# A scan attention with two mixtures behind it: attention without GpSimd, x in HBM between attention and feed-forward

## The chip, the cores and the metric

One core of one Trainium2 chip runs the whole kernel. The metric is the device time of that core in microseconds. The kernel before takes 3093.04 us (median of three runs, 3090.97 to 3093.88).

## What is computed

```python
for t in range(S):                       # S = 768, for each of 4 x 8 heads of 48
    new_re = ar * S_re - ai * S_im       # a is first scaled by min(|a|, 0.999) / (|a| + 1e-6)
    new_im = ar * S_im + ai * S_re
    S_re, S_im = new_re + k[t] (outer) v[t], new_im
    y[t] = q[t] @ S_re
x = _moe_ref(y as 3072 x 384)            # h = x @ w_in; g = cubic(h) / (1 + |b0||h| + |b1|h^2); g @ w_out
out = _moe2_ref(x)                       # eight experts, weights balanced by 8 Sinkhorn steps
```

## The kernel before

There are three stages. **Attention** goes over eight units (a batch and four of its eight heads; u = 0 to 7). Its natural part (`natural(u)`) holds 24 time steps of 48 elements on each of 128 partitions, 1152 a partition: it normalises a (squares, a root by Ln and Exp, a correction), makes the decay of each step in M2, forms running complex products within groups of six steps, across four groups and across 32 segments (two small TensorE transposes for the latter), rotates the phases by them and multiplies q and k with the phases into QP and KP, both in the tile QK. Its transposed part (`unit(u)`) turns M2, QP and KP by 18 groups of four TensorE transposes (L301) into MT, QT and KT with 96 partitions and 3072 columns. Then it goes through eight levels (0, 1, 2, 4, 8, 16, 32, 64) in two halves: at each, TensorE multiplies blocks of K and Q (L318, L331), VectorE scales the later halves of Q by products of decays (L386, `update`), and GpSimd scales the earlier halves of K by them and makes the next level's products, the totals (L660). For levels up to 16 a predicated copy takes the blocks into blk (L526), for 32 and 64 ScalarE copies them to AT. AT shares its place with MT and is cleared by ScalarE. At the end of a unit TensorE turns K back by chunks of 128 steps (L344), multiplies with V (L354) for the chunk states, VectorE adds these up, and TensorE makes y from AT, V, Q and the states (L369, L371). ScalarE takes y's high part (`yh`), VectorE the rest (`yl`).

The order of the work on each engine is written out by generators: `woven(unit(u), natural(u + 1))` takes one step of the unit and then as many natural steps of the next unit as `WEAVE` says for that step. All engines use the same list, so that their orders agree. The engines meet by semaphores alone. In the old order the 18 groups of transposes stand at the start of the unit, whose component copies VectorE and ScalarE take in turn, in six banks of PSUM.

**SyncE** issues all loads (`load_natural`, `load_v`) and moves y from `yh` and `yl` into `xh` and `xl` in SBUF, 10 transfers a unit (L748), with 128 rows of x each. `U` holds totals, K chunks, states and y at different times.

**Feed-forward** takes x in six tiles of 512 tokens. Each weight is split in a high and a low part, and each product takes three matmuls (L817 to L819). The weights come in 16 pieces of 384 KB (`load_piece`, L142 and L145) that ScalarE and VectorE split (`split`, L896 and L855) into two places in turn; w_gate is loaded behind piece 3, and ScalarE waits for it before its first step. **Experts** follow, sixteen half experts by six tiles.

## Time and profile before

The profiled execution took 3089.83 us; its span is 3087.9 us.

| What | us |
|---|---|
| Profiled execution, span | 3089.83, 3087.9 |
| Runs | 3093.04 (3090.97 to 3093.88) |
| TensorE busy | 2469.7 |
| VectorE busy | 1801.7 |
| ScalarE busy | 867.2 |
| GpSimd busy | 798.6 |
| Attention | 0 to 1013 |
| Feed-forward | 1013 to about 1452 |
| Experts | about 1452 to 3088 |

Read the busy time of each engine by stage: TensorE's large share is that of the two later stages, VectorE's and GpSimd's lie mostly in attention. The granted clock of TensorE is 2.4 GHz where the profile says 1.00 and 1.2 GHz where it says 0.50.

### The profile page before, as it was taken

To read this page: it belongs to the slowest core of one execution; us is meant where nothing else is said; L and a number is where in the kernel's file an instruction comes from. 1 tells how busy PE (TensorE), PEld (TensorE's weight loads), DVE (VectorE), ACT (ScalarE), POOL (GpSimd) and SP (SyncE) were. 2 spreads that over 40 slices of the span, in tenths; PEclk is the share of its full clock that TensorE was granted. 3 is DMA by queue.
4 is the path that set the end of the run, shared out by engine and by line. 5 is a ranking of instruction groups with operands and counts; after the bars stand their busy time and mean duration, and the time that the engine had idled before them with its cause. 6 is when DMAs were issued, how large, how long until landed. Compare 5 with 4: busy or idle time off the path is not lost.

```text
span 3087.9 us, 50395 instructions
## 1 busy us (share of the span) xinstructions
PE 2469.7 (80%) x22046; PEld 2190.5 (71%) x22046; DVE 1801.7 (58%) x2486; ACT 867.2 (28%) x1341; POOL 798.6 (26%) x471
## 2 busy tenths in 40 slices
PE   0353452443546899998999999999999999999999
PEld 0353352443535688875798988998989989898898
DVE  7989889888896798885533333333333333333333
ACT  1221221212212798896111111111111111111111
POOL 2645636646456366564000000000000000000000
PEclk9565665655656899999999999999999999999999
DMA  1020220201201300001000000000000000000001
GB/s 41 32 55 1 55 55 2 56 22 35 55 1 36 87 1 1 1 1 41 21 1 21 21 21 18 3 21 21 21 1 21 21 21 1 21 21 21 1 4 58
DMA packets 58251, 72.62 MB, mean 24 GB/s; under 512 B 28080, under 2 KB 44720, under 8 KB 58032
## 3 DMA queue, kind: packets, MB, share of 16 engines
q1 hardware_dynamic: 58032, 69.40, 7.7%
q8 instruction: 174, 2.85, 0.4%
q14 instruction: 45, 0.37, 0.0%
HBM read 55.23 MB, written 4.72 MB: 19 GB/s over the span
## 4 chain that ended last, share of the span: by engine, by line
PE 64%; ACT 1%; DVE 1%; issue 1%; POOL 0%; DMA 0%; SPq 0%; ACTq 0%; POOLq 0%
PE bank L817 21%; PE bank L819 21%; PE bank L818 21%; POOL gl L954 0%; PE bank L354 0%; ACT xh L901 0%; PE bank L331 0%; SPq L748 0%; ACT uq L923 0%; DMA entry<-in_moe_w_in 0%; ACT gh L940 0%; ACT bank L931 0%; PE bank L344 0%; DVE colv L1070 0%; DVE Hl L1090 0%
## 5 line engine op out<-in xcount | busy, mean ns | idle before, releaser
L1128 ACT ACTIVATE Hh<-bank 128x512 fp32r<-128x512 f32 x384 | 229.6, 598 | 1330.9 <-PE bank L819 1330.9
L1090 DVE SCALAR_TENSOR_TENSOR Hl<-bank,Hh 128x512 fp32r<-128x512 f32 x384 | 265.4, 691 | 536.1 <-ACT Hh L1128 535.8
L1096 DVE SCALAR_TENSOR_TENSOR acc<-bank,Pw,acc 128x384 f32<-128x384 f32 x384 | 237.0, 617 | 507.3 <-PE bank L819 507.3
L817 PE MATMUL bank<-W2h,Hh 128*128 128x384 f32 x1536 | 514.5, 335 | 0.0
L819 PE MATMUL bank<-W2h,Hl 128*128 128x384 f32 x1536 | 514.1, 335 | 0.0
L818 PE MATMUL bank<-W2l,Hh 128*128 128x384 f32 x1536 | 513.6, 334 | 0.0
L817 PE MATMUL bank<-xh,W1h 128*128 128x512 f32 x1152 | 457.1, 397 | 0.6 <-issue 0.6
L819 PE MATMUL bank<-xh,W1l 128*128 128x512 f32 x1152 | 457.1, 397 | 0.0
L818 PE MATMUL bank<-xl,W1h 128*128 128x512 f32 x1152 | 456.6, 396 | 0.0
L318 PE MATMUL bank<-QT,KT 96*32 96x32 f32 x9216 | 142.0, 236 | 321.7 <-issue 128.4
L318 PEld LDWEIGHTS bank<-QT,KT 96*32 96x32 f32 x9216 | 129.5, 149 | 335.1 <-issue 141.7
L817 PEld LDWEIGHTS bank<-W2h,Hh 128*128 128x128 f32 x1536 | 288.4, 188 | 3.6
L818 PEld LDWEIGHTS bank<-W2l,Hh 128*128 128x128 f32 x1536 | 288.4, 188 | 3.5
L819 PEld LDWEIGHTS bank<-W2h,Hl 128*128 128x128 f32 x1536 | 288.3, 188 | 0.0
L819 PEld LDWEIGHTS bank<-xh,W1l 128*128 128x128 f32 x1152 | 217.2, 188 | 52.1
L817 PEld LDWEIGHTS bank<-xh,W1h 128*128 128x128 f32 x1152 | 217.3, 189 | 48.9 <-issue 0.6
L818 PEld LDWEIGHTS bank<-xl,W1h 128*128 128x128 f32 x1152 | 217.2, 189 | 48.7
L660 POOL TENSOR_TENSOR KT<-KT,U 96x768 f32<-96x768 f32 x96 | 195.8, 2040 | 146.0 <-PE bank L331 71.3
L948 POOL TENSOR_TENSOR uq<-uq,ab 128x512 f32<-128x512 f32 x96 | 124.9, 1301 | 140.1 <-PE bank L819 57.8
L386 DVE TENSOR_TENSOR QT<-QT,U 96x768 f32<-96x768 f32 x96 | 131.9, 1374 | 25.0 <-DVE entry L386 4.9
L954 POOL TENSOR_TENSOR gl<-p,gh 128x512 fp32r<-128x512 f32 x96 | 126.5, 1318 | 49.5 <-ACT gh L940 49.5
L581 ACT COPY MT<-bank 32x384 f32<-32x384 f32 (+2 forms) x88 | 44.1, 501 | 318.3 <-PE bank L331 217.8
(145 smaller groups left out, 3861.1 us busy)
## 6 DMA issues: line engine op xcount, KB each, us to landing
W1r<-in_moe_w SPq DMA_DIRECT2D x16, 768.0 KB, 4.6
W2r<-in_moe_w SPq DMA_DIRECT2D x16, 768.0 KB, 6.3
entry<-in_a_re SPq DMA_DIRECT2D x8, 576.0 KB, 3.9
entry<-in_a_im SPq DMA_DIRECT2D x8, 576.0 KB, 5.5
entry<-in_q SPq DMA_DIRECT2D x8, 576.0 KB, 5.0
K<-in_k SPq DMA_DIRECT2D x8, 576.0 KB, 6.1
Vs<-in_v SPq DMA_DIRECT2D x8, 576.0 KB, 9.1
out<-acc SPq DMA_DIRECT2D x6, 768.0 KB, 3.6
```

The costliest lines, as they stand in the source:

```text
L318: ins = pe.matmul(bank[nb % 6][j * SUB:(j + 1) * SUB, n * SUB:(n + 1) * SUB], KT[:, s0:s0 + SUB], QT[:, s0:s0 + SUB], start=True, stop=Tru ...
L386: ve.tensor_tensor(out, a, b, op).then_inc(V.sem, V.tick(*name))
L581: ac.copy(out, x).then_inc(A.sem, A.tick(*name))
L660: po.tensor_tensor(out, a, b, op).then_inc(G.sem, G.tick(*name))
L817: pe.matmul(out, ah, bh, start=first, stop=False)
L818: pe.matmul(out, ah, bl, start=False, stop=False)
L819: return pe.matmul(out, al, bh, start=False, stop=last)
L948: po.tensor_tensor(uq_b[:, f % 2, :], uq_b[:, f % 2, :], ab_b[:, f % 2, :], ALU.mult).then_inc(G.sem, G.tick("q", f))
L954: po.tensor_tensor(gl_b[:, f % 2, :], p_b[:, f % RING, :], gh_b[:, f % 2, :].bitcast(F32), ALU.subtract).then_inc(G.sem, G.tick("g_low", f))
L1090: ve.scalar_tensor_tensor(out=Hl[hb][:, f, :], in0=bank[f][:, :], scalar=0.0, in1=Hh[hb][:, f, :].bitcast(F32), op0=ALU.max, op1=ALU.subtr ...
L1096: ve.scalar_tensor_tensor(out=row, in0=bank[4 + t][:, 0:D], scalar=Pw[:, n * PT + t, e:e + 1], in1=row, op0=ALU.mult, op1=ALU.add).then_in ...
L1128: ac.activation(Hh[hb][:, f, :], bank[f][:, :], ACT.Relu).then_inc(A.sem, A.tick("hidden_high", u, n, f))
```

## The change

GpSimd does nothing in attention. Its K scaling becomes part of VectorE's instruction: K and Q of a unit lie in one tensor `KQ`, and one instruction scales 768 columns of each, through an access pattern with the two places as one of its dimensions. The totals of a unit are made on VectorE behind the last scaling of the unit before. The normalisation of a is written with fewer passes: ScalarE adds the square of the root and the linear correction. The passes on im, the rotation and the products with k move to VectorE.

There are two tensors KQ, used in turn by units, and AT, the totals, DEC, the states, K chunks and y have places of their own; AT is cleared once at the start. All 18 component copies go to ScalarE, through two banks that they share with the K chunks. The decay transposes of the next unit stand in its natural part, those of q and k behind the unit's last scaling and K chunks. Blocks have three banks, sums two.

x goes to a tensor in HBM: four stores a unit instead of ten moves. A tile of 512 tokens is loaded from it by two transfers; tile 0 during attention, tiles 1 to 3 at the start of feed-forward ahead of the third weight piece, 4 and 5 behind the fifth and the seventh. The raw expert weights lie where a, q and the pieces lay. The values and the three-matmul products of the later stages are unchanged. The diff, cut:

```diff
+NUDGE, LARGE = 1e-9, 4e18
...
-WEAVE = (0, 0, 0, 0, 0, 0, 3, 1, 1, 0, 2, 2, 2, 0, 2, 1, 2, 1, 1, 3, 2, 3, 2, 0, 0, 1, 2, 1, 4, 3, 1, 1, 2, 2, 2, 2, 1, 0)
+WEAVE = (2, 2, 2, 2, 2, 2, 2, 2, 2, 2, 2, 2, 2, 2, 1, 0, 1, 1, 1, 1)
...
+    x_store = nc.dram_tensor("x_store", (2, D, NTOK), F32, kind="Internal").ap()
+    x_first = sb(ctx, "x_first", [P, 2, KD, TT], F32R)
...
+    def load_x(n):
+
+        sp.wait_ge(L_x.sem, L_x.at("x", ((n + 1) * TT - 1) // S * 2 + 1))
+        for i in range(2):
+            sp.dma_start(x_tile(n)[:, i, :, :].bitcast(F32), x_store[i].rearrange("(k p) t -> p k t", p=P)[:, :, n * TT:(n + 1) * TT]).then_inc(
+                L_tile.sem, L_tile.tick("x tile", n))
+
+    def x_tile(n):
+        return x_first if n == 0 else x_rest[:, NTT - 1 - n, :, :, :]
...
+        yh, yl = (sb(st, n, [P, HU // 2, S], F32R) for n in ("yh", "yl"))
...
+        KQ = [sb(st, f"KQ{i}", [HD2, 2 * HU * S]) for i in range(2)]
+        MT = sb(st, "MT", [HD2, HU * S])
+        AT = sb(st, "AT", [P, HC, CH])
+        TOT = sb(st, "TOT", [HD2, HU * S - HC * 2])
+        DEC = sb(st, "DEC", [HD2, 2, HC])
+        states = sb(st, "states", [HD2, NCH, HU, HD])
+        KN = sb(st, "KN", [P, (NCH - 1) * HU, HD2])
...
+        def block_bank(u, nb):
+            return bank[(u * N_BLOCKS + nb) % 3]
...
+        TURNS = [("component", 0, k) for k in range(N_G)]
+        SUMS = []
+        for u in range(NU):
+            TURNS += [("component", u + 1, k) for k in range(6) if u + 1 < NU]
+            TURNS += [("k_natural", u, c) for c in range(NCH - 1)]
+            TURNS += [("component", u + 1, k) for k in range(6, N_G) if u + 1 < NU]
...
+        def turn_bank(*name):
+            return bank[3 + turn_at[name] % 2]
...
             def natural(u):
-                for _ in range(11 + (GRP - 1) + (NGRP - 1)):
+                for _ in range(9):
+                    yield
+                pe.wait_ge(A.sem, A.at("decay_twice", u))
+                for i in range(6):
+                    turn(u, "decay", i)
...
+                for _ in range(4):
...
+                for _ in range(7):
+                    yield
+                for name in ("q", "k"):
+                    pe.wait_ge(V.sem, V.at(name + "_turned", u))
+                    for i in range(6):
+                        turn(u, name, i)
+                        if i % 3 == 2:
+                            yield
...
+                pe.wait_ge(A.sem, A.at("component", u, N_G - 1))
...
+                    if li:
+                        pe.wait_ge(V.sem, V.at("scaled", u, half, li - 1))
+                    wait_block_bank(u, nb)
...
+                pe.wait_ge(V.sem, V.at("scaled", u, 1, 7))
...
+                    wait_turn_bank("k_natural", u, c)
+                    out = turn_bank("k_natural", u, c)
...
                     pe.wait_ge(A.sem, A.at("k_natural", u, c))
...
+                pe.wait_ge(A.sem, A.at("diagonal_copied", u))
...
+                yield
+                ve.wait_ge(A.sem, A.at("squares", u))
+                stt(w0, w0, LARGE, w1, ALU.min, ALU.add, "square_sum", u)
+                yield
+                yield
+                ve.wait_ge(A.sem, A.at("root_square", u))
+                tt(w3, w0, w3, ALU.mult, "near_one", u)
+                yield
+                yield
+                ve.wait_ge(A.sem, A.at("correction", u))
+                tt(w2, w2, w3, ALU.mult, "inverse_magnitude", u)
+                settle()
+                stt(re, re, NUDGE, w2, ALU.add, ALU.mult)
+                yield
+                tt(im, im, w2, ALU.mult)
+                tt(w0, w0, w2, ALU.mult)
+                yield
...
-                ve.wait_ge(G.sem, G.at("phase_im", u))
...
+                settle()
+                stt(M2[:, :, 0, :], nat(w0), MAX_MAG, nat(w1), ALU.min, ALU.mult, "decay", u)
...
+                tt(g4(w1), g4(im), over_group(0), ALU.mult)
+                tt(g4(w3), g4(re), over_group(1), ALU.mult)
...
+                tt(QP[:, :, 0, :], nat(Q), nat(re), ALU.mult)
+                tt(QP[:, :, 1, :], nat(Q), nat(im), ALU.mult, "q_turned", u)
+                yield
+                tt(KP[:, :, 0, :], nat(K[:, :]), nat(re), ALU.mult)
+                tt(KP[:, :, 1, :], nat(K[:, :]), nat(im), ALU.mult, "k_turned", u)
...
-                if size > 1:
-                    ve.wait_ge(G.sem, G.at("totals", u, half, size))
+
+                lo, n = half * HN, HN // (2 * size)
+                tl = tot[size][:, lo // size:(lo + HN) // size].rearrange("p (n u) -> p n u", u=2)[:, :, ::-1]
+                kq = KQ[u % 2][:, lo:lo + HN]
+                if size == 1:
+                    kq = bass.AP(kq.tensor, kq.offset, [list(kq.ap[0]), [HU * S + 1, 2], [2, n]])
+                    tt(kq, kq, tl.rearrange("p n u -> p u n"), ALU.mult, "scaled", u, half, li)
+                else:
+                    kq = bass.AP(kq.tensor, kq.offset, [list(kq.ap[0]), [2 * size, n], [HU * S + size, 2], [1, size]])
+                    tt(kq, kq, tl.unsqueeze(3).broadcast_to([HD2, n, 2, size]), ALU.mult, "scaled", u, half, li)
+
+            def totals(u):
+                ve.wait_ge(A.sem, A.at("component", u, 5))
+                for size in (1, 2, 4, 8, 16, 32, 64):
+                    tl = tot[size].rearrange("p (n u) -> p n u", u=2)
+                    nxt = tot[2 * size] if size < 64 else DEC[:, u % 2, :]
+                    tt(nxt, tl[:, :, 0], tl[:, :, 1], ALU.mult, "totals", u, 2 * size)
+                    settle()
...
+                    ve.wait_ge(V.sem, V.at("scaled", u, half, li - 1))
+                    update(u, half, size, li)
...
+                if u + 1 < NU:
...
+                    totals(u + 1)
...
+                        decay = DEC[:, u % 2, :].rearrange("p (h c) -> p h c", h=HU)[:, :, c].unsqueeze(2).broadcast_to([HD2, HU, HD])
...
-                act(w0, re, ACT.Square)
+                act(w0, re, ACT.Square, bias=nudge)
                 act(w1, im, ACT.Square, "squares", u)
                 yield
                 yield
-                yield
-                ac.wait_ge(V.sem, V.at("clamped", u))
-                act(w2, w1, ACT.Ln)
-                ac.wait_ge(A.sem, A.n)
-                act(w2, w2, ACT.Exp, "inverse_root", u, scale=-0.5)
-                yield
-                yield
-                yield
-                ac.wait_ge(V.sem, V.at("magnitude", u))
-                act(w1, w3, ACT.Ln, bias=eps_mag)
-                ac.wait_ge(A.sem, A.n)
+                ac.wait_ge(V.sem, V.at("square_sum", u))
+                act(w2, w0, ACT.Ln)
+                settle()
+                act(w2, w2, ACT.Exp, scale=-0.5)
+                settle()
+                act(w3, w2, ACT.Square, "root_square", u)
+                yield
+                yield
+                ac.wait_ge(V.sem, V.at("near_one", u))
+                act(w3, w3, ACT.Identity, "correction", u, scale=-0.5, bias=three_halves)
+                yield
+                yield
+                ac.wait_ge(V.sem, V.at("inverse_magnitude", u))
+                act(w1, w2, ACT.Ln, scale=EPS_MAG, bias=unit_)
+                settle()
                 act(w1, w1, ACT.Exp, "inverse_sum", u, scale=-1.0)
-                yield
                 yield
                 yield
                 ac.wait_ge(V.sem, V.at("decay", u))
                 copy(M2[:, :, 1, :], M2[:, :, 0, :], "decay_twice", u)
                 yield
+                if u:
+                    ac.wait_ge(V.sem, V.at("scaled", u - 1, 1, 1))
+                for i in range(6):
+                    take_turned(u, "decay", i)
+                    if i % 2:
+                        yield
+                for _ in range(4 + 1 + len(DIST) + 7):
+                    yield
+                for name in ("q", "k"):
+                    for i in range(6):
+                        take_turned(u, name, i)
+                        if i % 3 == 2:
+                            yield
+
+            def take_turned(u, name, i):
+                k_tr = GROUPS.index((name, i))
+                ac.wait_ge(T.sem, T.at("turned", u, name, i))
+                copy(four_steps(turned_place(u, name), i), turn_bank("component", u, k_tr)[0:HD2, :].rearrange("p (t n) -> p n t", t=4),
+                     "component", u, k_tr)
...
-                        ac.wait_ge(A.sem, A.n)
+                for _ in small_blocks():
+                    yield
...
+                for c in range(NCH - 1):
+                    ac.wait_ge(T.sem, T.at("k_natural", u, c))
+                    copy(KN[:, c * HU:(c + 1) * HU, :].rearrange("p n d -> p (n d)"), turn_bank("k_natural", u, c)[:, 0:HU * HD2], "k_natural", u, c)
                 ac.wait_ge(V.sem, V.at("blk", u, len(LEVELS) * 2 - 1))
                 for j in range(CH // SUB):
                     copy(AT[j * SUB:(j + 1) * SUB, :, j * SUB:(j + 1) * SUB], blk[j * SUB:(j + 1) * SUB, :, :], "diagonal_copied", u)
-                for c in range(NCH - 1):
-                    ac.wait_ge(T.sem, T.at("k_natural", u, c))
...
+                for src, dst in ((yh, x_store[0]), (yl, x_store[1])):
+                    for r in range(2):
+                        rows = dst[hh * DU:(hh + 1) * DU, b * S:(b + 1) * S].rearrange("(g r e) t -> r e g t", r=2, e=HD)[r]
+                        sp.dma_start(rows, src[r * 64:r * 64 + HD, :, :].bitcast(F32)).then_inc(L_x.sem, L_x.tick("x", u))
...
+            load_a(0)
+            load_qk(0)
             load_v(0)
-            for u in range(NU + 1):
-                if u < NU:
-                    sp.wait_ge(V.sem, V.at("q_turned", u))
-                    sp.wait_ge(G.sem, G.at("k_turned", u))
-                    if u + 1 < NU:
-                        load_natural(u + 1, L_a, ((re, "a_re"), (im, "a_im")), "a")
-                    else:
-                        load_piece(0)
-                        load_piece(1)
-                if u:
-                    sp.wait_ge(V.sem, V.at("y_low", u - 1))
-                    move_y(u - 1)
+            sp.wait_ge(V.sem, V.at("k_turned", 0))
+            load_a(1)
+            load_qk(1)
+            for u in range(NU):
                 if u + 1 < NU:
-                    load_natural(u + 1, L_qk, ((Q[:, :], "q"), (K[:, :], "k")), "q and k")
-                if 0 < u < NU:
-                    sp.wait_ge(T.sem, T.at("y", u - 1, 3))
-                    load_v(u)
+                    sp.wait_ge(V.sem, V.at("k_turned", u + 1))
+                if u + 2 < NU:
+                    load_a(u + 2)
+                    load_qk(u + 2)
+                elif u + 2 == NU:
+                    load_piece(0)
+                    load_piece(1)
+                sp.wait_ge(V.sem, V.at("y_low", u, 3))
+                move_y(u)
+                if u + 1 < NU:
+                    load_v(u + 1)
+                if u == 2:
+                    load_x(0)
...
-        gpsimd_attention()
...
-            pe.wait_ge(L_x.sem, L_x.at("x", NU - 1))
...
+                    tile, fb = divmod(f, NF1)
+                    if fb == 0:
+                        pe.wait_ge(L_tile.sem, L_tile.at("x tile", tile))
...
-            ac.wait_ge(L_x.sem, L_x.at("x", NU - 1))
...
+            for c in (T, V, A, G):
+                sp.wait_ge(c.sem, c.at("attention"))
+            for n in range(1, 4):
+                load_x(n)
             for j in range(2 * N_PIECE - 2):
                 sp.wait_ge(V.sem, V.at("split", j))
                 load_piece(j + 2)
+                if j in (2, 4):
+                    load_x(3 + j // 2)
```

## Rows read from the trace of the kernel before

**Rows 1.** which stretches: each woven unit and the last; columns as printed in its second line.

```profile
core 0: us, PE busy (x) PEld busy (x) DVE busy (x) ACT busy (x) POOL busy (x), PEclk, DMA share, GB/s
443.10:566.30 123.20, 53.71 (x1520) 49.94 (x1520) 107.63 (x133) 27.40 (x38) 68.27 (x34) 0.58 0.14 35
...
935.70:1013.00 77.30, 53.56 (x1516) 49.88 (x1516) 45.83 (x50) 19.28 (x31) 40.33 (x28) 0.59 0.14 33
```

**Rows 2.** views by tile; columns: line, engine, operation, count, shortest/median/longest ns, first and last start.

```profile
L386 DVE TENSOR_TENSOR QT<-QT,U x96: 953/955/3104, 104.5 to 991.4; 96x768 f32<-96x768 f32 x96
L386 DVE TENSOR_TENSOR QT<-QT,MT x32: 954/1755/2450, 85.4 to 956.7; 96x1536 f32<-96x1536 f32 x16, 96x768 f32<-96x768 f32 x16
...
L386 DVE TENSOR_TENSOR QK<-entry x16: 1358/3768/3844, 68.5 to 929.9; 128x1152 f32<-128x1152 f32 x16
...
L526 DVE COPY_PREDICATED blk<-masks,bank x96: 568/579/599, 87.1 to 981.8; 128x384 f32<-128x384 int32 x96
```

**Rows 3.** timeline of the natural part ahead of unit 0; columns: start us, us, engine, line, operation.

```profile
5.45 0.70 DVE L563 MEMSET blk<- 128x768 f32 x1
...
11.38 2.21 ACT L578 ACTIVATE W<-entry 128x1152 f32<-128x1152 f32 x2 [4.88 <-DVE EX L569]
...
35.90 1.03 DVE L386 TENSOR_TENSOR W<-entry 128x384 f32<-128x384 f32 x2
...
48.14 0.42 DVE L392 COPY X<-bank 48x256 f32<-48x256 f32 x1 [0.96 <-PE bank L276]
...
57.72 0.36 DVE L392 COPY PG<-W 128x384 f32<-128x384 f32 x1
58.11 5.04 DVE L386 TENSOR_TENSOR W<-entry,PG 128x1152 f32<-128x1152 f32 x2
58.16 7.46 POOL L660 TENSOR_TENSOR W<-entry,PG 128x1152 f32<-128x1152 f32 x2 [30.35 <-DVE PG L392]
65.72 2.63 DVE L386 TENSOR_TENSOR entry<-W 128x1152 f32<-128x1152 f32 x2 [2.57 <-POOL W L660]
```

**Rows 4.** timeline of unit 0's first blocks and of unit 7.

```profile
77.90 5.40 PE L301 MATMUL bank<-ident,QK 128*96 128x128 f32 x48
...
85.40 1.75 DVE L386 TENSOR_TENSOR QT<-QT,MT 96x1536 f32<-96x1536 f32 x1 [1.37 <-PE bank L318]
...
948.17 1.75 DVE L386 TENSOR_TENSOR QT<-QT,MT 96x1536 f32<-96x1536 f32 x1 [1.37 <-PE bank L318]
...
964.29 1.51 PE L318 MATMUL bank<-QT,KT 96*32 96x32 f32 x96 [1.57 <-POOL KT L660]
...
985.97 5.38 PE L331 MATMUL bank<-QT,KT 96*64 96x64 f32 x48 [0.90 <-POOL KT L660]
...
991.76 3.38 ACT L581 COPY MT<-blk 32x768 f32<-32x768 f32 x4
...
995.29 3.82 PE L344 MATMUL bank<-ident,KT 96*128 96x96 f32 x20 [3.94 <-ACT MT L581]
...
998.90 6.53 PE L354 MATMUL bank<-Vs,U 128*96 128x48 f32 x40
...
1012.53 0.42 DVE L386 TENSOR_TENSOR U<-bank,U 112x256 fp32r<-112x256 f32 x1
```

**Rows 5.** stretches at the end of unit 7; columns: stretch, length, TensorE busy, granted clock, DMA share, GB/s.

```profile
999.00:1009.00 10.00, 10.00 (x77) 0.51 0.01 2
1009.00:1013.00 4.00, 3.08 (x56) 1.00 0.00 0
```

**Rows 6.** timeline of the start of feed-forward.

```profile
1021.81 0.76 PE L817 MATMUL bank<-xh,Wi_h 128*128 128x512 f32 x1 [9.72 <-DMA xl<-U]
...
1026.95 0.83 ACT L896 CAST Wi_h<-entry 128x768 fp32r<-128x768 f32 x1
```

**Rows 7.** DMA issues from 1454 to 1466; columns: tiles, issuer, count, size each, us to landing.

```profile
W1r<-in_moe_w SPq DMA_DIRECT2D x1, 768.0 KB, 4.5
W2r<-in_moe_w SPq DMA_DIRECT2D x1, 768.0 KB, 6.2
```

More of the change, by code:

```diff
@@ L183, in build @@
         EX = sb(st, "EX", [HD, 2, HU, NSEG])
+        KT, QT = ([k[:, i * HU * S:(i + 1) * HU * S] for k in KQ] for i in range(2))
         w0, w1, w2, w3 = (W[:, i * NAT:(i + 1) * NAT] for i in range(4))
@@ L269, in tensor_attention, with turn @@
         def tensor_attention():
-            def natural(u):
-                for _ in range(11 + (GRP - 1) + (NGRP - 1)):
+            def turn(u, name, i):
+                k_tr = GROUPS.index((name, i))
+                wait_turn_bank("component", u, k_tr)
+                out = turn_bank("component", u, k_tr)
+                for t in range(4):
+                    ins = pe.matmul(out[0:HD2, t * P:(t + 1) * P], SOURCE[name][:, 4 * i + t, :, :].rearrange("p c d -> p (c d)"),
+                                    ident[:, :], is_transpose=True, start=True, stop=True)
+                ins.then_inc(T.sem, T.tick("turned", u, name, i))
@@ L539, in unit @@
                     nxt = states[:, c + 1, :, :]
-                    ds = bank[2 + c % 2][0:HD2, 0:DU].rearrange("p (h e) -> p h e", h=HU)
+                    ds = sum_bank("state", u, c)[0:HD2, 0:DU].rearrange("p (h e) -> p h e", h=HU)
                     if c == 0:
-                        for half in range(2):
-                            totals_made(u, half, CH)
                         ve.wait_ge(T.sem, T.at("chunk_state", u, c))
@@ L572, in vector_attention @@
                 pass
+            totals(0)
             for u in range(NU):
@@ L722, in unit @@
+                    copy(yh[rows, g, cols], sum_bank("y_low", u, i)[rows, 0:n], "y_high", u, i)
                     yield
```

357 lines of the change are left out of this document (93 added, 264 removed).

## Prediction

> **What bounds the kernel now.** Read the page's engine totals and its 40 slices first: attention fills the first third, and only there is VectorE busy nearly all the time; behind it TensorE is the limit and the change alters little. So the work is to price attention. The stretches by unit show the seven woven units alike at 123.1 us with VectorE busy for 108 of them, and the last unit, which has nothing to weave, at 77.3 [rows 1]. VectorE is the bound of a woven unit, but not by its own work: the shortest and the median duration of one form differ widely. A half scaling takes 0.953 us at best and 2.9 us or more at times; a pass of 1152 elements into QK takes 1.36 at best and 3.77 in the median, while the predicated copy, with one SBUF tensor of this kind, hardly varies (0.57 to 0.60) [rows 2]. The timeline tells why: passes that start beside a GpSimd pass take 2.5 us each, and those right behind it, with GpSimd idle, 1.32 [rows 3]. The excess is waiting for GpSimd, which is busy 68 us of a unit [rows 1].
>
> The Trainium skill ("SBUF — State Buffer", Who interferes with whom) says that a VectorE instruction with two SBUF inputs contends with a GpSimd one that reads SBUF, the loser blocked outright. The rows agree in size; by that rule the whole excess goes, which is also what the short durations used below assume.
>
> **The change, start.** The clearing of AT is new: 3072 elements a partition, from 768 in 0.70 us [rows 3] (so 2.8 at most), I take 2.6, ahead of the first ScalarE square, now at 11.4, then at 14.0. From there to the last product into KP: squares 2.2; sum 1.4; three ScalarE passes 3.5; product 1.4; one ScalarE pass 1.2; two VectorE passes 2.8, two more 2.7, decay 1.4; hand-overs 0.4: 31.0. The group products are unchanged, from 35.9 to the end before 48.1 (11.3 us without the 0.95 us wait for TensorE), then that wait, then 48.1 to 58.1, 9.9 us with its own wait [rows 3]. Ten passes of 1.32 (four and two of rotation, four into QP and KP) and two small clears: 13.4. Together 66.6. The transposes of q start behind QP and lie beside KP; those of k are six groups whose copies are now all ScalarE's 0.58 with two banks instead of six. At a cost between 0.62 (copy bound) and 0.83 (half clock) each, taken 0.83, plus the last copy: 72.3. The first blocks need 1.3 us as now (83.9 to 85.4) [rows 4]. So VectorE's first scaling is at 73.8 against 85.40 [rows 4]: **11.6 us gained**. The decay transposes hide behind the group products; without that cover they would cost about 5 us once.
>
> **A woven unit, VectorE's run.** GpSimd's K scalings go into VectorE's instruction as doubled length: 16 scalings of 1536 elements, 1.755 each, the time of that length now [rows 2, 4] = 28.1; twelve predicated copies of 0.58 = 7.0 [rows 2]. The next unit's natural part, as above: four single passes of 1.39 and M2 included, seven in all, 9.7; group products 11.3; segments 9.9; ten passes 13.4. Its waits: one is exposed, three ScalarE passes (3.5) of which a scaling and a copy (2.3) cover all but 1.3; other hand-overs 1.1. Sum 28.1 + 7.0 + 44.3 + 2.4 = **81.8**. The nine component copies of VectorE leave it; ScalarE takes them beside this. TensorE's block sets take 1.51 us at half clock [rows 4] and their half alternates with the other, with 2.3 us of VectorE plus natural work between, so they are hidden; without the natural work they still are. On TensorE the wait for the decay copies has block sets queued behind it: decay ready + 1.2 + 1.5 (two groups) + 1.5 (set) = 4.2, VectorE comes back for that set after 2.3 + 3.4 = 5.7. Covered by 1.5 us.
>
> **A woven unit, its end.** All of natural work is spent when the last scaling ends (the new order spends two steps a main step). Take that as zero. Totals of the next unit, 3072 elements in seven passes, 4.3 us, lie beside the rest and are free. What is late next is a chain of TensorE and ScalarE: K chunks 3.85 with the last ScalarE copy at 4.4; four diagonal copies 3.4 [rows 4], to 7.8; only then the first q copy, 8.4, for which TensorE's third group of transposes waits in its order, with the chunk states queued behind it. That group to 9.3. Then forty state products 6.5, nine more groups, and y, 6.6 as in the last unit [rows 4]. A group is 0.45 from the twelve in 5.40 us at full clock [rows 4], 0.9 at half. The granted clock in this part of the last unit was 0.51, one of two levels (1.2 GHz), and 1.00 (2.4 GHz) from 1009 on, after TensorE had been busy nearly without a gap from 986 [rows 5]. So 9.3 + 6.5 + 4.0 + 6.6 = 26.4 at the early end and 9.3 + 6.5 + 8.1 + 10 = 33.9 if half clock holds; plus 1.5 for the next unit's first blocks: 28 to 35.5. I take **30**, nearer the first, since y in the last unit got the high clock in its second half. The period is 81.8 + 30 = 112 (110 to 117): seven units 784.
>
> **The last unit.** It has no natural work: twelve steps of 2.33 = 28.0, two scalings 3.6, then the 64-wide blocks (5.38 for all [rows 4]) with two scalings, 5.4: 37. Then 3.9 + 6.5 (the diagonal copies end at 7.8, beside it) + 6.6 + 1.0 for the last halves = 18. Together 55.3 against 64.8 now (948.17 to 1012.95) [rows 4]. Attention ends at 73.8 + 784 + 55.3 = 913.1 instead of 1012.95: **99.9 us gained**.
>
> **SyncE's queue and the start of feed-forward.** Now ten moves of y hold up TensorE for 9.7 us and the third weight piece is split 14.0 behind y's end [rows 6]. Afterwards TensorE can start 2 us behind y's end, since tile 0 of x is loaded early, but ScalarE still waits for w_gate ahead of its steps, and in the queue in front of it are four stores of y (1.2 MB), six loads of x tiles (4.7 MB) and two pieces (0.8 MB): 6.7 MB. Two loads of 0.79 MB each were both in 6.6 us after the first issue [rows 7]; less 2.3 of latency that is about 370 GB/s: 6.7 MB need 18, plus 2: 20. So that point is **6 us later**. Then each x load pair of 1.6 MB is put ahead of pieces 5 and 7, 4.2 us each, of which about 2.7 were slack: 3 in all. Sum 9 lost. Bounds: 4, if the pieces' slack takes it all and the rate is a little higher; 36, if all moves at the rate of the present y moves (1.2 MB in 8.6 us, 140 GB/s [rows 6]). The nearer row is the weight load, with long rows and HBM on one side. Everything else in the two later phases is the same work at other addresses.
>
> **Sum.** 3089.8 (profiled; span 3087.9) − 99.9 + 9 = 2998.9. The profiled run was 3.2 below the median of 3093.04, so I give **3002**.
>
> **Rivals.**
> - *Long ends* (0.17): half clock stays through each unit's end and hand-overs add to it. For it: the mean clock of a woven unit is 0.58 [rows 1]. Period 118: 3002 + 7 × 6 = 3044.
> - *Short ends* (0.12): TensorE's denser work brings the high clock early, and natural work covers the waits. Period 106: 2960.
> - *Fused scaling at two cycles an element* (0.06): the new operand jumps between the K and the Q half of one tensor after each run of 1 to 64 elements, an access no row has. If each element then costs two, 14 scalings cost 1.6 more each, 22.4 a unit, 179 in all: 3181, slower. It decides from 0.81 us a scaling on, about 1.5 cycles. Against it: the scalings with stride 2 reach 0.954, as fast as contiguous ones [rows 2].
> - *The contention doesn't go* (0.02): VectorE passes stay near their medians although GpSimd idles; then added work and lost waits cancel: about 3090.
> - *The queue* (0.05): the x loads at the slow rate, 3029, inside the range.
>
> A second page rule bears on the third rival: the Trainium skill ("SBUF — State Buffer", Door 1: The DMA port swizzle) has 16-byte lines, with a penalty for each access that crosses to a new one and at least two hits a line wanted. By the first half the scalings of size 1 and 2 would be dearer, about 3.2 × 2 a unit, 3053; by the second they are not. The stride-2 row speaks for the second.
>
> **Chances and range.** The forecast itself has 0.58. A measurement tells about 0.2% (6 us) from no change. Faster 0.92 (forecast, long and short ends, queue), same 0.02 (contention stays), slower 0.06 (scaling at two cycles). The range, 2950 to 3060, takes in long and short ends and the queue and leaves out the contention and the scaling rival and what lies beyond the bounds of the others.
>
> **What would show it.** GpSimd without a row in attention; 96x1536 scalings near 1.76 (third rival: above 2.5), QK passes near 1.36; unit periods near 112, with VectorE idle some 20 us at each end while ScalarE copies diagonals and components; VectorE's first scaling near 74, attention over near 913; behind it a w_gate copy some 20 us later, and an expert phase of unchanged length. I am wrong if the periods lie outside 110 to 117, if VectorE waits in the run (81.8), or if feed-forward loses much more than 9.

## The result, and the profile after

The changed kernel takes 2940.52 us (median of 4 runs, 2939.69 to 2945.7) against 3092.01 in the same session: ratio 0.9515, interval 0.9503 to 0.9526. I had said 3002, with 2950 as the low end: the sign was right, the size outside the range. The profiled execution spans 2939.9 us.

The stretches of the changed kernel, for unit 2 (its run of scalings, then its end), for the last unit (the same two) and for the start of the feed-forward network; they answer to [rows 1]:

```profile
core 0: us, PE busy (x) PEld busy (x) DVE busy (x) ACT busy (x) POOL busy (x), PEclk, DMA share, GB/s
284.50:362.10 77.60, 29.25 (x1217) 25.65 (x1203) 74.19 (x114) 17.26 (x23) 0.00 (x0) 0.57 0.11 27
362.10:390.90 28.80, 25.21 (x327) 22.28 (x328) 9.51 (x20) 14.92 (x26) 0.00 (x0) 0.72 0.20 79
813.75:858.20 44.45, 23.69 (x1186) 21.84 (x1172) 33.62 (x28) 3.76 (x8) 0.00 (x0) 0.58 0.19 44
858.20:876.40 18.20, 17.00 (x148) 15.95 (x148) 5.38 (x14) 7.53 (x13) 0.00 (x0) 0.62 0.00 1
876.40:899.40 23.00, 5.98 (x18) 4.45 (x18) 1.83 (x2) 1.69 (x4) 0.00 (x0) 0.65 0.88 292
```

GpSimd is empty in attention. A woven unit is 77.6 + 28.8 = 106.4 here, 105.6 in the mean over seven (first scalings at 74.80 and 813.75), against 123.1 before. VectorE stands still for no more than 3.4 us inside the run. By tile, the scalings and the passes into QK, which answer to [rows 2]:

```profile
L417 DVE TENSOR_TENSOR KQ<-KQ,TOT x96: 1739/1755/1759, 94.1 to 856.5; 96x1536 f32<-96x1536 f32 x96
L417 DVE TENSOR_TENSOR KQ<-KQ,MT x32: 1745/1750/1757, 74.8 to 824.7; 96x1536 f32<-96x1536 f32 x32
...
L417 DVE TENSOR_TENSOR QK<-entry x16: 1351/1354/1359, 61.5 to 778.9; 128x1152 f32<-128x1152 f32 x16
```

Shortest and longest are now the same; QK had 3768 ns in the median. The fused scaling of K and Q costs what a contiguous one of its length cost.

| Step | Predicted | Measured |
|---|---|---|
| First scaling | 73.8 | 74.80 |
| Run of scalings, woven unit, mean | 81.8 | 77.6 |
| End of a woven unit, mean | 30 | 28.0 |
| Seven periods | 784 | 739.0 |
| Last unit | 37 + 18 = 55.3 | 44.4 + 18.2 = 62.6 |
| Attention ends | 913.1 | 876.4 |
| Tile 0's first x_low behind that, more than before | +9 | +9.1 |
| Rest of the feed-forward network | 0 | -4.5 |
| Experts, first to last matmul with W2l | 0 | -16.0 |

The time is 61.5 us below the forecast: 36.7 from attention, 20.4 from what follows it, and 4.4 from the median lying 0.6 above this profile's span, where I had put 5.0. The last three rows of the table rest on these lines, before (first fence) and after:

```profile
L861 DVE TENSOR_TENSOR xl<-bank,xh x18: 678/680/692, 1109.1 to 1439.2; 128x512 fp32r<-128x512 f32 x18
...
L818 PE MATMUL bank<-W2l,Hh x1536: 334/334/346, 1493.7 to 3083.1; 128*128 128x384 f32 x192
```

```profile
L825 DVE TENSOR_TENSOR x_first<-bank,x_first x3: 680/681/691, 981.6 to 982.8; 128x512 fp32r<-128x512 f32 x3
L825 DVE TENSOR_TENSOR x_rest<-bank,x_rest x15: 680/681/693, 1047.8 to 1307.2; 128x512 fp32r<-128x512 f32 x15
...
L782 PE MATMUL bank<-W2l,Hh x1536: 334/334/346, 1361.7 to 2935.1; 128*128 128x384 f32 x192
```

From first to last W2l matmul it is 1589.4 before and 1573.4 after, though the same matmuls run. That nobody had forecast, so it came first.

### The profile page after: what moved, and what is told of

Read it like the earlier page. It is cut to its first block, busy times and chain, and to the rows that moved or that the text cites. A ratio compares the mean times of both kernels' runs of the same rounds, so it can differ in the third digit from the quotient of the medians.

```text
span 2939.9 us, 49938 instructions
## 1 busy us (share of the span) xinstructions
PE 2440.5 (83%) x22046; PEld 2161.6 (74%) x22046; DVE 1619.4 (55%) x2473; ACT 903.1 (31%) x1421; POOL 257.3 (9%) x199
## 4 chain that ended last, share of the span: by engine, by line
PE 73%; DVE 18%; issue 4%; ACT 3%; DMA 1%; POOL 0%; SPq 0%; DVEq 0%; ACTq 0%; POOLq 0%
PE bank L781 22%; PE bank L783 22%; PE bank L782 22%; DVE KQ L417 6%; DVE W L417 5%; DVE entry L417 2%; PE bank L303 2%; PE bank L385 1%; DVE blk L546 1%; DVE QK L417 1%; PE bank L375 1%; ACT W L600 1%; PE bank L351 1%; PE bank L400 1%; ACT AT L603 1%
## 5 line engine op out<-in xcount | busy, mean ns | idle before, releaser
L783 PE MATMUL bank<-x_rest,W1l 128*128 128x512 f32 x960 | 374.7, 390 | 0.0
L782 PE MATMUL bank<-x_rest,W1h 128*128 128x512 f32 x960 | 374.6, 390 | 0.0
L781 PE MATMUL bank<-x_rest,W1h 128*128 128x512 f32 x960 | 373.8, 389 | 0.0
L351 PE MATMUL bank<-KQ 96*32 96x32 f32 x9216 | 130.6, 225 | 114.4 <-issue 88.3
L351 PEld LDWEIGHTS bank<-KQ 96*32 96x32 f32 x9216 | 117.9, 137 | 131.4 <-issue 95.5
L783 PEld LDWEIGHTS bank<-x_rest,W1l 128*128 128x128 f32 x960 | 180.2, 188 | 37.7
L782 PEld LDWEIGHTS bank<-x_rest,W1h 128*128 128x128 f32 x960 | 180.2, 188 | 36.2
L781 PEld LDWEIGHTS bank<-x_rest,W1h 128*128 128x128 f32 x960 | 180.3, 188 | 36.0
L417 DVE TENSOR_TENSOR KQ<-KQ,TOT 96x1536 f32<-96x1536 f32 x96 | 168.2, 1753 | 8.7 <-PE bank L351 4.7
L603 ACT COPY AT<-bank 32x384 f32<-32x384 f32 (+1 forms) x64 | 30.1, 470 | 309.8 <-PE bank L364 309.4
L781 PE MATMUL bank<-gh,Wo_h 128*128 128x512 f32 x288 | 113.7, 395 | 8.2 <-POOL gl L917 8.0
```

What stands on the lines that cost most here:

```text
L351: ins = pe.matmul(out[j * SUB:(j + 1) * SUB, n * SUB:(n + 1) * SUB], kt[:, s0:s0 + SUB], qt[:, s0:s0 + SUB], start=True, stop=True, tile_p ...
L417: ve.tensor_tensor(out, a, b, op).then_inc(V.sem, V.tick(*name))
L603: ac.copy(out, x).then_inc(A.sem, A.tick(*name))
L781: pe.matmul(out, ah, bh, start=first, stop=False)
L782: pe.matmul(out, ah, bl, start=False, stop=False)
L783: return pe.matmul(out, al, bh, start=False, stop=last)
```

## Experiments on the two later stages: where x lies

Start addresses in a partition, as the program lays its buffers out, before: xh 18368, Wi_h 106208. After: x_first 18368, x_rest 44768, Wi_h 106208; W1h 143840. The W1l matmuls by form (count, busy us, mean ns), before and after:

```profile
L819 PE MATMUL bank<-xh,W1l 128*128 128x512 f32 x1152 | 457.1, 397 | 0.0
```

```profile
L783 PE MATMUL bank<-x_rest,W1l 128*128 128x512 f32 x960 | 374.7, 390 | 0.0
...
L783 PE MATMUL bank<-x_first,W1l 128*128 128x512 f32 x192 | 77.1, 402 | 0.0
```

By their starts in the timeline, three such matmuls take 0.70 us before and 0.68 with x_rest. First guess: the start of x modulo 64. Four kernels with gaps of 32 bytes (the two from after have them around x_rest and around x_first):

```
 # b_x_only_shift (before); b_x_shift has gap0 alone
+    sb(ctx, "gap0", [P, 8])
     xh = sb(ctx, "xh", [P, KD, NTOK], F32R)
     xl = sb(ctx, "xl", [P, KD, NTOK], F32R)
+    sb(ctx, "gap1", [P, 8])
```

> The kernel before with 32 unused bytes ahead of xh and 32 behind xl, so that xh and xl begin at an odd multiple of 32 bytes (in the kernel before: a multiple of 64) and every other buffer keeps its address. By the theory that the pitch of the 128x512 matmuls of the feed-forward network and the experts hangs on where x lies, the 4320 matmuls with x as moving operand fall from a pitch of 0.2333 us to 0.2267 us, which takes 4320 x 0.0067 = 29 us off: some 3063 us, ratio 0.990 to 0.992. By the rival that the later stages are shorter in the changed kernel because x is no longer written during attention, or for another reason that leaves with attention, nothing moves: 3092 us, ratio 1.000.

> The kernel before with 32 unused bytes ahead of xh only: xh and xl, and every buffer behind them, move by 32 bytes. x then begins at an odd multiple of 32 bytes and the weights and gh at a multiple of 64. Theory 1, only the moving operand's start counts: the x matmuls (4320) go at 0.2267 us instead of 0.2333, those of the second layer of the feed-forward network (gh and gl moving, 864 of them) at 0.2333 instead of 0.2267: 29 - 6 = 23 us off, 3069 us. Theory 2, moving operand and weights must begin alike modulo 64 bytes: the x matmuls stay at 0.2333 us, nothing gained: 3092 us.

> The changed kernel with 32 unused bytes ahead of x_rest and behind it: x_rest then begins at a multiple of 64 bytes, as x did in the kernel before. If the place of x made the later stages shorter, the 5/6 of the 4320 x matmuls that read x_rest go at 0.2333 us: 3600 x 0.0067 = 24 us more, 2964 us, ratio 0.959. If not, 2940 us, ratio 0.951.

> The changed kernel with 32 unused bytes ahead of x_first and behind it: x_first then begins at an odd multiple of 32 bytes, as x_rest does. By the place of x, the 720 matmuls that read x_first gain 0.0067 us each: 4.8 us off, 2936 us, ratio 0.9495. If the place of x does nothing, 2940.5 us, ratio 0.951.

Measured: 0.9999, 1.0000, **0.9580** (2963.66 us) and 0.9523. So 32 bytes under x_rest cost 20 us, yet the same step in the other places gave nothing. (The first text errs: what lies behind the gaps moves by 64 bytes.) In a_x_rest_shift the W2l matmuls span 1589.4 us, as in the kernel before, and from tile 0's first x_low to the first of them it is 384.4 us, before 384.6 and after 380.1; so both of the last two rows of the table are the place of x:

```profile
L784 PE MATMUL bank<-W2l,Hh x1536: 334/334/338, 1367.6 to 2957.0; 128*128 128x384 f32 x192
```

Place matters, but not the start alone. Second guess, the distance of x from the weights, modulo 128:

> The kernel before with 32 unused bytes ahead of xh and 96 behind xl: xh and xl move by 32 bytes, all that lies behind them, weights and gh, by 128. New theory, from the four kernels with 32-byte gaps: a 128x512 matmul goes at a pitch of 0.2267 us where the moving operand and the weights begin at addresses that differ by a multiple of 128 bytes, and at 0.2333 us elsewhere (difference modulo 128: x against weights in the kernel before 96, with the gaps so far 64 and 96, all slow; x_rest against weights 0, fast; gh against Wo_h 0, fast). Here it is 0 for all x matmuls: 4320 x 0.0067 = 29 us off, 3064 us, ratio 0.990 to 0.992. Rival, the place is not the cause and only the form of the tensor counts (six tiles of two parts in place of two long rows): 3093 us, ratio 1.000.

> The changed kernel with 32 unused bytes ahead of x_first and 96 behind it, so that x_first too lies a multiple of 128 bytes from the weights. By the difference modulo 128, the 720 matmuls that read x_first fall from 0.2333 to 0.2267 us: 4.8 us off, 2937 us. By the rival that something else singles out x_first, 2942 us.

Measured: 0.9999 (0.9990 to 1.0009) and 0.9523. Refuted too: both distances are 128 modulo 256. What fits all rows is a distance of 0 modulo 256: 224, 192 and 128 were slow, x_rest (61440 = 240 x 256 from Wi_h) is fast. Two kernels from before set it to 0, the first with gap0 of 32 and gap1 of 224 bytes, the second with gap1 of 224 alone:

> The kernel before with 32 unused bytes ahead of xh and 224 behind xl: the moving x then begins a multiple of 256 bytes from the weights, and both begin where x_rest and its weights begin modulo 64 in the changed kernel. If a difference of start addresses modulo 256 sets the pitch of the x matmuls: 4320 x 0.0067 = 29 us off, 3064 us. If the difference is not it: 3093 us, and what makes x_rest fast stays open.

> The kernel before with 224 unused bytes behind xl and none ahead of xh: x stays where it was, the weights are moved until they lie a multiple of 256 bytes from it; now both begin at a multiple of 64 bytes. If only the distance modulo 256 counts, the x matmuls go at the faster pitch as with both moved: 3071 us, ratio 0.992, from the first to the last matmul with W2l 1570.5 us in place of 1589.4. If both must also begin at an odd multiple of 32 bytes, nothing: 3094 us and 1589 us.

Measured: **0.9924** (0.9904 to 0.9944, 3071.16 us) and **0.9916** (0.9887 to 0.9945, 3067.99 us). The view by tile of b_x_only_shift, then of b_w_224:

```profile
L820 PE MATMUL bank<-W2l,Hh x1536: 334/334/340, 1496.7 to 3085.0; 128*128 128x384 f32 x192
```

```profile
L819 PE MATMUL bank<-W2l,Hh x1536: 334/334/346, 1489.2 to 3059.7; 128*128 128x384 f32 x192
```

1588.3 against 1570.5 us. So a change of nothing but 224 unused bytes takes 26 us off the kernel before; where x itself begins does not count. In the timeline of the experts, over some 120 us, the mean distance from the start of one W1 matmul with x to the next start is:

| Kernel | x from the weights, modulo 256 bytes | Start to start, us |
|---|---|---|
| before, b_x_shift, a_x_rest_shift (x_rest) | 224 | 0.2331 |
| b_x_only_shift | 192 | 0.2332 |
| b_x_aligned | 128 | 0.2334 |
| b_x_al256, b_w_224, after (x_rest) | 0 | 0.2276 to 0.2278 |

The step is 5.5 ns, not the 6.7 of my texts, which is part of why they expected 29 us. x_first follows the same rule: 0.2331 at 224 and 192 and 0.2278 at 0 (in the last kernel below); its 720 matmuls are worth 4 us, too little to see in the ratios of a_x_first_shift and a_x_first_aligned. What the chip does with this distance was not shown; only the dependence is. The gap behind x moves all buffers behind it together, so a distance from another of them is not excluded either. The Trainium skill ("SBUF — State Buffer", Who interferes with whom) calls TensorE's two read ports, for the moving operand and for the weights, independent; by that the pitch would not depend on their distance, and here it does: before and b_w_224 differ by 18.9 us over 3456 matmuls, 5.5 ns each. The measurement decides.

## Experiments on attention

**Is it contention?** Idle work on GpSimd, and K's half of the scalings back on it.

```
+            for u in range(NU):
+                po.wait_ge(A.sem, A.at("component", u, N_G - 1))
+                for _ in range(NOISE):            # 24
+                    po.tensor_tensor(nb_[:, :], na[:, :], na[:, :], ALU.mult)...
```

> The changed kernel with idle work on GpSimd in attention: 24 multiplications of 96x768 in each unit, between two buffers of its own, while VectorE works as before. By the reason that the prediction named for most of the gain (VectorE and GpSimd hinder each other at their shared access to SBUF; taking the K scalings from GpSimd makes VectorE's instructions short), the VectorE instructions that run beside it become longer, by up to the 1.3 us that the scalings and copies of the kernel before stood beside GpSimd, 20 to 60 us in all: 2960 to 3000 us. If the two do not hinder each other, 2941 us.

> The changed kernel with the K half of every scaling back on GpSimd (14 multiplications of 96x768 in each unit), the Q half alone on VectorE; all else as changed. VectorE then has 14 shorter instructions in each unit (1.75 us for K and Q together, about 0.95 for Q alone where undisturbed: 11 us less in a unit), yet is disturbed by GpSimd for 14 x 2.1 = 29 us in each unit. By the prediction's reason (the contention is what the change takes out) this kernel is slower by more than it saves: the run with work added on GpSimd gave 0.37 us for each us that GpSimd was busy, so 29 x 0.37 = 11 us a unit lost against 11 saved, and K's path of 2.1 to 3.5 us for each scaling is longer than VectorE's pair: 0 to 60 us slower, 2945 to 3005 us. If the contention were small, it would be faster than the changed kernel: 2860 to 2900 us.

Measured: **1.0016** (1.0007 to 1.0025), all the gain gone, and 0.9700 (0.9684 to 0.9716). VectorE's timeline beside that added work, and GpSimd's group:

```profile
334.55 0.59 DVE L547 COPY_PREDICATED blk<-masks,bank 128x384 f32<-128x384 int32 x1
335.04 1.33 DVE L421 SCALAR_TENSOR_TENSOR W<-W 128x1152 f32<-128x1152 f32 x1
336.30 3.02 DVE L418 TENSOR_TENSOR KQ<-KQ,MT 96x1536 f32<-96x1536 f32 x1
...
347.37 2.51 DVE L421 SCALAR_TENSOR_TENSOR entry<-entry,W 128x1152 f32<-128x1152 f32 x1
```

```profile
L700 POOL TENSOR_TENSOR nb<-na 96x768 f32<-96x768 f32 x192 | 428.0, 2229 | 572.1 <-ACT KQ L604 557.6
```

Work that touches no buffer of VectorE makes its scaling 3.02 us instead of 1.75 and a two-input pass 2.51 instead of 1.36. The predicated copy, whose other input is in PSUM, stays at 0.59. Not every pass with two SBUF inputs is caught: the sum of squares at 335.04 has two and stays at 1.33 with GpSimd busy beside it. Each of the 428 us of GpSimd costs 0.36 us of attention (957 against 802 from 74 on). My 20 to 60 us were far too low for 155. With K's half back, the run is 85.8 us in the mean instead of 77.6 although VectorE has half of each fused scaling less to do, the mean period 113.2; attention is 56 us longer. So the move of K to VectorE pays, though it doubles those scalings. It is a part of the gain: attention fell by 137 us. The other passes that left GpSimd, the shorter normalisation and the new orders bring the other 80 or so, and no run tells them apart.

**Does fusing K and Q matter?** Two instructions of 96x768, both on VectorE.

> The changed kernel with K and Q scaled by two VectorE instructions of 96x768 in place of one of 96x1536, both on VectorE. Measured for one of 96x1536: 1.75 us; for one of 96x768, undisturbed, 0.95 us (the totals). If the cost is per element with some 0.15 us to start each: 14 x 8 x 0.15 = 17 us more, 2958 us. If the interleaved pair of halves cost something by itself, the same or less: 2941 us or below.

Measured 0.9523 (0.9509 to 0.9538): not told apart from 0.9515. The run is 78.5 us, 1.0 longer, not 2.1. Both this and my 81.8 have one error: I added durations. In the timeline of the changed kernel:

```profile
284.52 1.75 DVE L417 TENSOR_TENSOR KQ<-KQ,MT 96x1536 f32<-96x1536 f32 x1 [0.20 <-PE bank L351]
286.19 0.59 DVE L546 COPY_PREDICATED blk<-masks,bank 128x384 f32<-128x384 int32 x1
286.67 1.34 DVE L420 SCALAR_TENSOR_TENSOR W<-W 128x1152 f32<-128x1152 f32 x1
287.94 1.75 DVE L417 TENSOR_TENSOR KQ<-KQ,MT 96x1536 f32<-96x1536 f32 x1
```

Start to start they are 1.67, 0.48 and 1.27: each begins 0.07 to 0.11 before the last one's end. Not all do, but over the 113 instructions of a run the durations add up to 80.2 us, and the time in which VectorE is busy is 74.2 (77.6 less 3.4): 6.0 us are overlap. My sum had 79.4 of durations and 2.4 of waits. So of the 4.2 us too many, 6.0 are overlap, less 0.8 of durations and 1.0 of waits that I had too few.

**What is the end of a unit made of?** The changed kernel's timeline there:

```profile
362.08 3.85 PE L375 MATMUL bank<-ident,KQ 96*128 96x96 f32 x20 [8.36 <-DVE KQ L417]
...
366.34 3.38 ACT L603 COPY AT<-blk 32x768 f32<-32x768 f32 x4
...
369.75 1.06 ACT L603 COPY KQ<-bank 96x512 f32<-96x512 f32 x2
...
370.38 0.64 PE L303 MATMUL bank<-ident,QK 128*96 128x128 f32 x4 [2.71 <-ACT KQ L603]
...
370.86 2.40 PE L385 MATMUL bank<-Vs,KN 128*96 128x48 f32 x16
```

ScalarE copies the diagonal for 3.38 us before it empties a bank of turned q, and TensorE stands 2.71 us for that with the states queued behind. a_diag_later puts those copies in two pairs among the q and k copies; a_turns_first undoes the move of the q and k transposes.

```
-                ac.wait_ge(V.sem, V.at("blk", u, len(LEVELS) * 2 - 1))
-                for j in range(CH // SUB):
-                    copy(AT[...], blk[...], "diagonal_copied", u)
                 yield
+                ac.wait_ge(V.sem, V.at("blk", u, len(LEVELS) * 2 - 1))
                 for c in range(NCH - 1):
                     if c % 2:
+                        for j in range(c - 1, c + 1):
+                            copy(AT[...], blk[...], "diagonal_copied", u)
                         yield
```

> The changed kernel with ScalarE's four diagonal copies (3.38 us in each unit, ahead of the q copies in its order) in two pairs among the q and k copies instead. In the end of the changed kernel's units TensorE stands behind ScalarE's copies of turned groups, and the first of them waits for these 3.38 us. If they lie on the path of the end, 7 x 1.5 to 3.4 = 10 to 24 us off, 2918 to 2932 us. If the end is bound by TensorE's and VectorE's chain of states instead, nothing: 2942 us.

> The changed kernel with the move undone: q and k are transposed and copied at the start of their own unit, ahead of its first block, as a block of their own. The end of a unit then falls from 28.9 us to the 18.2 us that the last unit's end takes, 7 x 10.7 = 75 us off, and the start of units 1 to 7 grows by the 12 transposes with their copies, from the start of the kernel before 12 to 14 us each when nothing lies beside them, 84 to 98 us on. Theory that the move pays: +9 to +23 us, 2951 to 2965 us. Rival, that the copies in the end cost as much there as at the start: within 5 us of 2942 us.

Measured: **0.9405** (0.9391 to 0.9419), 31 us less than the changed kernel, above the 10 to 24 that I expected; and 0.9494 (0.9480 to 0.9508), at most a little faster than the changed kernel, where I expected 9 to 23 us more; the rival was right. Stretches of unit 2, the end in a_diag_later, then the end and the start of the next unit in a_turns_first:

```profile
356.00:379.50 23.50, 21.55 (x330) 18.95 (x332) 9.57 (x21) 14.87 (x26) 0.00 (x0) 0.84 0.25 97
```

```profile
363.60:381.60 18.00, 17.32 (x154) 16.29 (x155) 9.25 (x20) 7.51 (x13) 0.00 (x0) 0.64 0.32 128
381.60:390.50 8.90, 7.11 (x174) 5.20 (x171) 0.30 (x1) 7.54 (x13) 0.00 (x0) 1.00 0.82 196
```

Without the wait this end falls from 28.8 to 23.5 (in the mean from 28.0 to 23.5), more than the 2.71. TensorE stands 1.6 us less, and for almost the same matmuls it is busy 3.7 us less, as its clock is higher: mean 0.84 of 2.4 GHz against 0.72. And 18.0 + 8.9 = 26.9 is no more than the changed kernel's 28.0: the move of the transposes, with ScalarE's order as the change left it, brings nothing. With the diagonal copies out of the way the period is 3.4 us shorter than in a_turns_first (101.2 against 104.6), whose own diagonal copies nobody moved.

**The start of the feed-forward network.**

```profile
889.79 0.47 SPq L931 DMA_DIRECT2D Wg<-in_moe_w_gate  x1
899.28 0.21 ACT L870 CAST Wg_h<-Wg 128x24 fp32r<-128x24 f32 x1 [21.27 <-DMA Wg<-in_moe_w_gate]
```

> The changed kernel with the one load of w_gate issued in attention, in unit 2, in place of behind the x loads. In the changed kernel ScalarE waits for it 21.3 us, to 22.9 us behind y's end, with the first activation behind it in its order. By the prediction's reason for the lost 9 us (w_gate stands behind the 3.9 MB of x in the queue), the feed-forward network gains 15 to 18 us: its second pair of pieces is then what comes last: 2922 to 2926 us. By the rival that the pieces, which also stand behind the x loads in the same queue, come hardly earlier than w_gate did, 1 to 4 us: 2937 to 2940 us.

> The changed kernel with no x load ahead of the pieces: x tiles 1 to 5 are issued behind pieces at steps 3, 5, 7, 9 and 11, so only the stores of y (0.8 MB) stand ahead of w_gate and the second pair of pieces. In the changed kernel w_gate is copied 22.9 us and the third piece split 23 us behind y's end. By the prediction's reason (the x loads ahead in the queue are what this stage loses) both land at some 10 to 13 us behind it, as in the kernel before (13.9): 9 to 12 us off, 2931 to 2935 us. If the queue's order is not what counts, 2942 us.

Measured: 0.9519 (0.9503 to 0.9535), nothing, where I expected 15 to 18 us, and **0.9472** (0.9458 to 0.9486), 2931.0 us. With w_gate there from the start, ScalarE waits 19.79 us for the next weight piece instead: 6.7 MB go through the stretch of 23 us at 292 GB/s, and whatever is last of them ends it. With the x loads behind the pieces w_gate is copied 9.5 us behind y's end (878.9):

```profile
888.49 0.21 ACT L870 CAST Wg_h<-Wg 128x24 fp32r<-128x24 f32 x1 [7.92 <-DMA Wg<-in_moe_w_gate]
```

**The last unit.** TensorE's first bursts there, what it waited for from 814 to 860, and the instruction queue in 813 to 860 (packets, MB):

```profile
816.56 1.34 PE L351 MATMUL bank<-KQ 96*32 96x32 f32 x128 [2.39 <-issue]
...
822.14 1.63 PE L351 MATMUL bank<-KQ 96*32 96x32 f32 x100 [4.25 <-issue]
...
824.33 0.63 PE L351 MATMUL bank<-KQ 96*32 96x32 f32 x27 [0.55 <-DVE KQ L417]
```

```profile
PE bank L351 <- issue: 15.8, 8, 4.2
...
q8 instruction: 11, 0.18, 1.6%
```

From one pause on issue to the next there are 127 or 128 matmuls (100 + 27 for one) with about as many weight loads, and eleven transfers bring 0.18 MB. The Trainium skill ("Runtime: NRT & Kernel Launch", Instruction fetch mechanics) has instructions refilled in blocks of 256, and their fetch hidden by the pace of issue; the rows agree with the block, not with the hiding. a_last_half leaves matmuls out:

```
-                        for j in range(CH // SUB):
+                        for j in range(CH // SUB if u + 1 < NU else 2):
```

> The changed kernel with half of the 32-wide block matmuls of the last unit left out (48 instead of 96 in each set; the two upper quarters of those blocks are then not computed, so the output is not the reference's). VectorE's work in that unit is unchanged. Theory: TensorE is held up by the supply of its instructions, 256 at a time; with half of them the pauses come half as often and hide behind VectorE, so the run of scalings falls from 44.5 us towards the 37 predicted, 6 to 8 us off: 2933 to 2936 us. Rival: the pauses belong to the wait for VectorE's result at each set and not to the number of instructions; then the run stays within 2 us of 44.5 and the time near 2942 us.

Measured 0.9480 (0.9464 to 0.9496). The last unit's run is 34.4 us instead of 44.4, six transfers, no wait on issue left:

```profile
PE bank L351 <- DVE KQ L417: 8.0, 10, 1.2
PE bank L364 <- DVE KQ L417: 1.9, 3, 0.6
PE bank L375 <- DVE KQ L417: 1.8, 1, 1.8
```

So TensorE was held up by the number of its instructions; that it is their fetch is argued from the 256 between pauses and the transfers in that queue. Without that, the run is even below my 37: a scaling and a copy take 2.14 us from start to start, not 2.33. The trace of the kernel before had such pauses in its last unit, ahead of the row that I took my price from:

```profile
951.03 1.72 PE L318 MATMUL bank<-QT,KT 96*32 96x32 f32 x112 [2.37 <-issue]
```

The longest pause of the changed kernel, 4.25 us, lies where four stores of y and the load of v fill the DMA engines (up to 248 GB/s); that these lengthen it was not tried.

**All together.** x_first at a multiple of 256 bytes from the weights, w_gate early, x loads behind pieces, diagonal copies later:

> The changed kernel with four things at once: x_first moved by 32 bytes and all behind it by 256 (x_first is then a multiple of 256 bytes from the weights), w_gate loaded in attention, x tiles 1 to 5 loaded behind pieces, and the diagonal copies in two pairs among the q and k copies. By the sum of what each should give: x_first 4.8 us (720 x 0.0067), the loads 12 us (measured with them alone: 0.9472 against 0.9515 to 0.952), w_gate out of the queue 1 to 3 us, the diagonal copies 0 to 20 us: 2905 to 2925 us. If the x_first part and the copies do nothing: 2929 us.

Measured **0.9345** (0.9329 to 0.9360), 2891.57 us: 49 us below the changed kernel (53 by the ratios), faster than with any one of them, and below the 2905 to 2925 that I expected, as I had put the diagonal copies at 0 to 20 and they gave 31 by themselves. Its W2l matmuls span 1570.5 us, 2.9 less than after; the third weight piece is split 8.7 us behind y's end instead of 23.0.

## Why the prediction was off

- *First scaling*: 73.8 against 74.80. The sum by rows held: the last product into KP ends at 66.65, forecast 66.6, and the missing 1.0 lies in the transposes and copies of k behind it. (In the variants the first scaling is at 76.8 to 77.5, as their first load lands at about 7.0 us; in the two profiles compared here it lands at 5.0.)
- *Contention leaves*: right. Durations fell to the shortest of [rows 2], and a_noise shows by itself that GpSimd's work lengthens them. One reading was too wide: shortest and median of the 96 half scalings are 953 and 955 ns, so more than half of them were undisturbed; it was the passes into QK whose median was far off.
- *Woven run*, "sum 28.1 + 7.0 + 44.3 + 2.4 = 81.8": **this step failed**, in its size. Durations of VectorE rows were added where starts are what counts: 6.0 us of overlap in a run of 77.6. Seven times 4.2 us: 29.
- *Woven end*, "I take 30": 28.0. The chain was the right one, and the clock higher than half earlier than I let it be. "Nearly without a gap from 986" was a misreading: [rows 4] have TensorE idle for 3.94 us ahead of 995.29. Fourteen us over seven units (and 1.4 from rounding 111.8 up to 112). The rival of short ends (period 106, chance 0.12) had the right number by luck: 4.2 of its 6 us came from the run of scalings, which it left as it was.
- *Last unit*: 55.3 against 62.6. The end, 18, was right. "Without the natural work they still are", said of TensorE's blocks as hidden, **failed**: I hid TensorE's blocks behind VectorE by their busy time, 1.51 us a set, and left out the pauses on issue, 15.8 us here, which the trace of the kernel before shows too. Seven us the other way.
- *Queue behind attention*: 20 us against 22.9 for w_gate, 9 lost against 9.1. The mechanism held: a_x_behind_pieces gives it back. But what it holds up is any of the pieces, not w_gate, and the sum came out by luck: its terms were 6 and 3, and measured they are 9.0 (6.7 MB at 292 GB/s, not 370) and 0.1.
- *"The same work at other addresses"*: **this step failed**. It was a term put at nothing without a price; the addresses are worth 20.5 us here, and 26 were to be had in the kernel before.
- *Fused scaling at two cycles*: refused by the 1755 ns row. By the first half of the rule on 16-byte lines that I quoted from the Trainium skill ("SBUF — State Buffer", Door 1: The DMA port swizzle), the scalings of size 1 and 2 would be dearer; the group with MT, which holds those of size 1, takes 1750 ns, as its second half has it.

The range failed because its low end was one rival's time less 10 us, with the small errors of all terms taken to cancel. Three of them (run, end, addresses) had one sign and made some 64 us, and the last unit took back only seven.

## What to carry to other kernels

Sum start-to-start distances, not durations, for an engine that is busy back to back. Look at what stands in the order of the engine that empties a bank: four copies that nobody yet waited for cost 4.4 us a unit (period 105.6 against 101.2) because they stood first. And "the same work at other addresses" is a term to be priced: compare the mean of each matmul form between kernels, and try gaps of unused bytes between the moving operand and the weights before anything large.

## What the runs showed of the hardware

- 128x512 matmuls of this kernel (fp32r, hi and lo parts) follow each other by 0.2276 to 0.2278 us where the moving operand and the weights begin a multiple of 256 bytes apart, by 0.2331 to 0.2334 at 128, 192 and 224 modulo 256. With x_first the mean duration went from 402 to 397 ns at a distance of 0.
- In a stretch of 1186 small matmuls within 44 us TensorE stood 15.8 us in pauses on issue, 127 or 128 matmuls apart; they were gone with half of the 32-wide ones.
- GpSimd passes of 2.2 us on buffers of their own made VectorE instructions with two SBUF inputs up to 1.3 us longer, though not every one beside them; the predicated copy with one such input kept its 0.59 us.
- VectorE instructions without a wait between them began 0.07 to 0.11 us before the end that the profile shows for the one before: 6.0 us in a run of 113.
